# Slot 0 of the experts run among the last down products and logits, and ScalarE making expert weights' high parts from raw pieces

## The diff under test

Slot 0's row transposes stand between the last down products, and its hidden products begin before the logits of the last two tiles of tokens, which are placed inside them. Row loads of slots 2 and 3 go ahead of five of the eight pad stores. Slot 0 and 1's down products follow each other, with the other transposes halfway; the down result has two PSUM banks in turn. For every expert but the first, the casting DMA is gone: ScalarE copies each raw piece into the high part (`second_high`, `w_high`), in fixed places of its queue, and GpSimd subtracts once that piece is made. VectorE copies the token numbers ahead of the scaling. SyncE waits for the output stores at the end in place of GpSimd. The diff, with little context:

```diff
@@ -200,10 +200,10 @@
         yps = [psum[:, 2 + j, :] for j in range(BT)]
-        tails = [psum[:, b, :] for b in (5, 0, 1)]
+        tails = [psum[:, b, :] for b in (5, 7, 3)]
         tps, lps, rps = psum[:, 5, :], psum[:, 6, :], psum[:, 7, :]
         h3 = [psum[:, b, :] for b in range(2)]
-        x3, t3, y3 = psum[:, 2, :], [psum[:, 3 + b, :] for b in range(2)], psum[:, 5, :]
+        x3, t3, y3 = psum[:, 2, :], [psum[:, 3 + b, :] for b in range(2)], [psum[:, b, :] for b in (5, 7)]
...
@@ -228,10 +228,12 @@
         wraw_loaded, whi_loaded = [sems(f"w{n}raw_loaded", PIECES) for n in (1, 2)], [sems(f"w{n}hi_loaded", 2) for n in (1, 2)]
-        wlo_ready = sems("wlo_ready", 2)
+        wlo_ready, whi_made, high_step = sems("wlo_ready", 2), sems("whi_made", 2), sem("high_step")
+        all_stored = sem("all_stored")
         xr_loaded, xt_done, xthi_ready, xtlo_ready, meta_ready = sems("xr_loaded", 2), sem("xt_done"), sem("xthi_ready"), sem("xtlo_ready"), sem("meta_ready")
         h3_done, relu_ready, ht_done, hthi_ready, htlo_ready, y3_done = sem("h3_done"), sem("relu_ready"), sem("ht_done"), sem("hthi_ready"), sem("htlo_ready"), sem("y3_done")
-        y_scaled, yout_ready, y_stored = sem("y_scaled"), sem("yout_ready"), sems("y_stored", 2)
+        y3_half = sem("y3_half")
+        ytok_ready, yout_ready, y_stored = sem("ytok_ready"), sem("yout_ready"), sems("y_stored", 2)
         scatter_step = sem("scatter_step")
...
@@ -288,7 +290,7 @@
-        FIRST_PADS = 2
+        FIRST_PADS = 3
         X_PARTS, QK_PARTS = 6, 32
         def load_x(engine, k):
...
@@ -418,7 +420,7 @@
             sp.wait_ge(pads_known, 1)
-            for e in range(FIRST_PADS + 1):
+            for e in range(FIRST_PADS):
                 pad(e)
...
@@ -426,16 +428,19 @@
             load_rows(sp, 2, 0)
-            for e in range(FIRST_PADS + 1, E):
-                pad(e)
-            sp.wait_ge(pads_stored[1], 16 * (E - FIRST_PADS))
             sp.wait_ge(meta_ready, 2)
             load_rows(sp, 3, 1)
+            for e in range(FIRST_PADS, E):
+                pad(e)
             load_raw(1, 1, w2_raw, None)
                 load_raw(e, 1, w2_raw, 1)
+            stored = [sp.value_load(table[0:1, T_OUT + s:T_OUT + s + 1], min_val=16, max_val=16 * SLOTS) for s in range(2)]
+            for s in range(2):
+                sp.wait_ge(y_stored[s], stored[s])
+                sp.sem_inc(all_stored, 1)
         @block.gpsimd
...
@@ -605,9 +610,12 @@
                 for n in pieces:
-                    if n % (PIECES // 2) == 0:
-                        pool.wait_ge(whi_loaded[part][n // (PIECES // 2)], 16 * e + 16)
-                    pool.wait_ge(wraw_loaded[part][n], 16 * e + 16)
+                    if isinstance(e, int) and e == 0:
+                        if n % (PIECES // 2) == 0:
+                            pool.wait_ge(whi_loaded[part][n // (PIECES // 2)], 16 * e + 16)
+                        pool.wait_ge(wraw_loaded[part][n], 16 * e + 16)
+                    else:
+                        pool.wait_ge(whi_made[part], PIECES * e + n + 1)
                     o = s * EH + (2 * part * EW + n * CH)
...
@@ -632,16 +640,10 @@
             in_pause(FC - 1, 1, 3)
-            pool.wait_ge(h_ready, BLOCKS * FC)
-            load_hi(1, 1, 0)
             pool.wait_ge(early_stored, 16 * EARLY)
             pool.wait_ge(table_ready, 2)
-            split_lo(1, 1, 0, (0, 1))
-            pool.wait_ge(xr_loaded[0], 32)
-            pool.wait_ge(y_ready, BLOCKS * FC)
-            load_hi(1, 1, 1)
-            split_lo(1, 1, 0, (2, 3))
+            split_lo(1, 1, 0)
             split_lo(1, 1, 1)
             def scatter_out(i, s):
...
@@ -657,34 +659,22 @@
             def tile(i, s):
-                incoming = taken(i)
-                with pool.If(incoming > 0):
-                    pool.wait_ge(h3_done, 2 * i + 2)
-                    load_hi(incoming, incoming % 2, 0)
-                if s is not None:
-                    with pool.If(used > i - 1):
-                        scatter_out(i - 1, s)
+                with pool.If(used > i - 1):
+                    scatter_out(i - 1, s)
+                    incoming = taken(i)
+                    with pool.If(incoming > 0):
+                        split_lo(incoming, incoming % 2, 0)
                     half_in = taken(i - 1)
                     with pool.If(half_in > 0):
-                        pool.wait_ge(y3_done, i)
-                        load_hi(half_in, half_in % 2, 1)
-                with pool.If(incoming > 0):
-                    split_lo(incoming, incoming % 2, 0)
-                if s is not None:
-                    with pool.If(half_in > 0):
                         split_lo(half_in, half_in % 2, 1)
             used = pool.value_load(table[0:1, T_USED:T_USED + 1], min_val=E, max_val=SLOTS)
-            tile(0, None)
             with pool.Fori(0, (SLOTS - 1) // 2) as j:
                 scatter_out(SLOTS - 1, 0)
-            stored = [pool.value_load(table[0:1, T_OUT + s:T_OUT + s + 1], min_val=16, max_val=16 * SLOTS) for s in range(2)]
-            for s in range(2):
-                pool.wait_ge(y_stored[s], stored[s])
         @block.tensor
...
@@ -841,13 +831,17 @@
                     transpose_y(k, 0, tails[0], True)
+                    transpose_x(0, 0)
                 last_down(k, 2)
                 if closing:
+                    pe.wait_ge(slot_ready, k)
                     transpose_y(k, 1, tails[1], True)
                     logits(k, 0)
-                    transpose_y(k, 2, tails[2], True)
-                    logits(k, 1)
-                    logits(k, 2)
+            def last_logits():
+                logits(BLOCKS - 1, 1)
+                logits(BLOCKS - 1, 2)
             def transpose_y(k, j, into=tps, alone=False):
...
@@ -892,12 +886,6 @@
-            tokens_block(0, 0, True)
-            with pe.Fori(0, (BLOCKS - 1) // 2) as j:
-                tokens_block(2 * j + 1, 1, False)
-                tokens_block(2 * j + 2, 0, False)
-            tokens_block(BLOCKS - 1, 1, False, closing=True)
             def expert(i, part):
...
@@ -916,7 +904,7 @@
-            def expert_hidden(i):
+            def expert_hidden(i, between={}):
                 w = expert(i, 0)
...
@@ -926,10 +914,13 @@
                                              start=c == 0 and n == 0, stop=c == DC - 1 and n == 2)
-                    last.then_inc(h3_done, 1)
-            def transpose_h(i):
-                for b in range(EF // BANK):
+                        if c == DC - 1:
+                            last.then_inc(h3_done, 1)
+                        if (b, c) in between:
+                            between[b, c]()
+            def transpose_h(i, halves=range(EF // BANK)):
+                for b in halves:
                     pe.wait_ge(relu_ready, 2 * i + b + 1)
...
@@ -937,31 +928,40 @@
-            def expert_down(i):
+            def expert_down(i, r, halfway=None):
                 w = expert(i, 1)
-                pe.wait_ge(htlo_ready, 2 * i + 2)
-                wait(pe, y_scaled, i)
+                wait(pe, yout_ready, i - 1)
                 for f in range(EC):
+                    if f % (EC // 2) == 0:
+                        pe.wait_ge(htlo_ready, 2 * i + 1 + f // (EC // 2))
                     o = w + (2 * EW + f * D)
                     for n, (h, lo) in enumerate(((ht_hi, 0), (ht_hi, EW), (ht_lo, 0))):
-                        last = pe.matmul(y3, h[:, f * P:f * P + P], w_sb[:, columns(o + lo, D)],
+                        last = pe.matmul(y3[r], h[:, f * P:f * P + P], w_sb[:, columns(o + lo, D)],
                                          start=f == 0 and n == 0, stop=f == EC - 1 and n == 2)
+                    if f == EC // 2 - 1:
+                        last.then_inc(y3_half, 1)
+                        if halfway is not None:
+                            halfway()
                 last.then_inc(y3_done, 1)
-            transpose_x(0, 0)
-            expert_hidden(0)
+            tokens_block(0, 0, True)
+            with pe.Fori(0, (BLOCKS - 1) // 2) as j:
+                tokens_block(2 * j + 1, 1, False)
+                tokens_block(2 * j + 2, 0, False)
+            tokens_block(BLOCKS - 1, 1, False, closing=True)
+            expert_hidden(0, {(0, 1): lambda: transpose_y(BLOCKS - 1, 2, tails[2], True), (0, DC - 1): last_logits})
+            transpose_x(1, 1)
+            transpose_h(0)
             ranks(BLOCKS - 1)
             pe.matmul(lps[:, 0:E], ones[:, :], counts[:, BT, :], start=True, stop=True).then_inc(total_done, 1)
-            transpose_x(1, 1)
-            transpose_h(0)
             expert_hidden(1)
-            expert_down(0)
-            transpose_h(1)
+            transpose_h(1, (0,))
+            expert_down(0, 0, lambda: transpose_h(1, (1,)))
+            pe.wait_ge(slot_ready, BLOCKS)
+            expert_down(1, 1, lambda: transpose_x(2, 0))
             pe.wait_ge(table_ready, 2)
```

(83 more changed lines are left out.)

## What the kernel has to compute

```python
# q, k, v: (4, 8, 576, 64); attention that keeps the scores >= max - tau
x = attention(q, k, v)                        # -> (2304, 512) tokens
h = x @ w_in                                  # 512 -> 2048
x = (h - np.tanh(h)) @ w_out                  # 2048 -> 512
# expert layer: N = 2304 tokens, D = 512, E = 8 experts, F = 1024
logits = x @ w_gate
e_idx = np.argmax(logits, axis=1)
probs = np.exp(logits - logits.max(-1, keepdims=True))
probs /= probs.sum(-1, keepdims=True) + 1e-09
gate_w = probs[np.arange(N), e_idx]
eom = 1.0 / (1.0 + np.exp(-(x @ w_output_gate)))
for e in range(E):
    mask = e_idx == e
    h = np.maximum(x[mask] @ w1[e], 0.0)
    out[mask] = gate_w[mask, None] * eom[mask, e, None] * (h @ w2[e])
```

## Where the time went without the edit

| what | value |
|---|---|
| time, median of 3 runs | 1043.72 us (1040.44 to 1046.17) |
| time of the profiled execution | 1043.61 us |
| its span | 1042.0 us |
| TensorE busy, share of the span | 993.6 us, 95% |
| VectorE, ScalarE, GpSimd busy | 520.8, 347.9, 457.3 us |
| moved by DMA | 157.28 MB |

### Its profile

One profiled execution on the slowest core, in us unless ns is written; L12 is line 12 of the kernel. 1 busy time (PEld: TensorE's weight loads), 2 busy tenths in 40 slices (PEclk: granted clock), 3 DMA queues, 4 the chain that ended last, 5 costly groups with the idle time before them and its releaser, 6 DMA issues.

```text
span 1042.0 us, 20851 instructions
## 1 busy us (share of the span) xinstructions
PE 993.6 (95%) x6546; PEld 864.9 (83%) x6547; DVE 520.8 (50%) x1142; ACT 347.9 (33%) x651; POOL 457.3 (44%) x379
## 2 busy tenths in 40 slices
PE   4999999999999999999999999999899999999992
PEld 3888888888889899899898998997778888877781
DVE  5788888888846435435344353363413222231211
ACT  3777777777721111211211111112122222221210
POOL 4877887776302002113012021044547667575620
PEclk9999999999999999999999999998999999999997
DMA  7676556672453320200200200066697887878400
GB/s 250 225 242 230 180 179 236 234 261 63 111 181 90 111 61 1 75 17 21 71 0 30 60 0 30 1 242 233 203 361 240 279 268 247 297 247 264 144 32 20
DMA packets 62989, 157.28 MB, mean 151 GB/s; under 512 B 11102, under 2 KB 23518, under 8 KB 58720
## 3 DMA queue, kind: packets, MB, share of 16 engines
q1 hardware_dynamic: 43216, 80.35, 24.6%
q0 software_dynamic: 16992, 71.33, 18.9%
q10 hardware_dynamic: 2736, 5.00, 1.7%
HBM read 139.78 MB, written 18.19 MB: 152 GB/s over the span
## 4 chain that ended last, share of the span: by engine, by line
PE 72%; DMA 9%; issue 6%; POOL 2%; POOLq 2%; DVE 2%; ACT 1%; SPq 1%; DVEq 0%; ACTq 0%
PE psum L796 20%; PE psum L804 18%; PE psum L708 8%; PE psum L740 8%; DMA w_sb<-w_experts 7%; PE psum L722 7%; PE psum L947 4%; PE psum L927 4%; PE psum L865 1%; POOLq L656 1%; POOL w_sb L612 1%; DMA routed<-pad_rows 1%; PE psum L857 1%; POOL out L651 1%; PE psum L937 0%
## 5 line engine op out<-in xcount | busy, mean ns | idle before, releaser
L612 POOL TENSOR_TENSOR w_sb<-w_raw,w_sb 128x1024 f32 (+1 forms) x64 | 151.4, 2390 | 98.8 <-DMA w_sb<-w_experts 73.1
L1250 DVE TENSOR_TENSOR g<-psum,tanh 128x384 f32<-128x384 f32 x96 | 53.4, 557 | 204.9 <-ACT tanh L1049 204.9
L1049 ACT ACTIVATE tanh<-psum 128x384 f32<-128x384 f32 x96 | 47.2, 492 | 280.2 <-PE psum L796 280.2
L796 PE MATMUL psum<-x_hi,win_hi 128*128 128x384 f32 x384 | 132.4, 345 | 0.0
L796 PE MATMUL psum<-x_hi,win_lo 128*128 128x384 f32 x384 | 129.2, 336 | 0.0
L796 PE MATMUL psum<-x_lo,win_hi 128*128 128x384 f32 x384 | 128.9, 336 | 0.0
L927 PE MATMUL psum<-w_sb,xt_hi 128*128 (+1 forms) x368 | 120.3, 408 | 6.4 <-DVE xt_lo L1357 2.5
L991 ACT ACTIVATE prob<-psum,negmax 128x576 f32<-128x576 f32 x144 | 101.2, 740 | 57.1 <-DVE negmax L1162 57.1
L947 PE MATMUL psum<-w_sb,ht_hi 128*128 (+1 forms) x368 | 115.7, 395 | 4.5 <-DVE ht_lo L1363 3.3
L1179 DVE SCALAR_TENSOR_TENSOR prob<-psum,thr,prob 128x576 f32<-128x576 f32 x144 | 112.0, 815 | 13.2 <-ACT prob L991 4.8
L708 PE MATMUL psum<-klo,qst 128*128 128x288 f32 x320 | 102.1, 338 | 16.8 <-DVE qst L1214 12.4
(11 more groups left out here) (160 smaller groups left out, 1744.3 us busy)
## 6 DMA issues: line engine op xcount, KB each, us to landing
w_raw<-w_experts SPq DMA_DIRECT2D x64, 512.0 KB, 4.2
w_sb<-w_experts POOLq DMA_DIRECT2D x32, 1024.0 KB, 8.3
raw<-qk SPq DMA_DIRECT2D x16, 640.0 KB, 4.4
khi<-qk POOLq DMA_DIRECT2D x16, 640.0 KB, 6.9
qst<-qk POOLq DMA_DIRECT2D x16, 576.0 KB, 8.4
xr<-routed ACTq DMA_DIRECT2D x19, 257.0 KB, 5.0
raw<-q_packed SPq DMA_DIRECT2D x16, 288.0 KB, 6.2
x_t<-xpair SPq DMA_DIRECT2D x16, 288.0 KB, 2.2
```

The costliest lines, as they stand in the source:

```text
L612: pool.tensor_tensor(w_sb[:, columns(o + EW, CH)], raw_part[:, n * CH:n * CH + CH], w_sb[:, columns(o, CH)], ALU.subtract).then_inc(wlo_re ...
L796: last = pe.matmul(hps[f % 2], w[:, o:o + P], x[:, c, :], start=c == 0 and n == 0, stop=c == DC - 1 and n == 2)
```

## Expected

The prediction took TensorE to set the time from the common layer's last down products on. It summed 3.5 + 2.5 - 3.5 + 5 to 7.5 to 8 us off 1043.7, so 1036 us, range 1029 to 1042.

## Timing with the edit

The edit saved 0.84% of the run time.

| what | before | after |
|---|---|---|
| time, median (5 runs each) | 1043.72 us (1040.44 to 1046.17) | 1035.56 us (1034.37 to 1036.21) |
| ratio | | 0.9916, 95% interval 0.9893 to 0.994 |
| profiled execution, its span | 1043.61, 1042.0 us | 1036.21, 1034.6 us |
| VectorE, ScalarE, GpSimd busy | 520.8, 347.9, 457.3 us | 556.9, 400.5, 440.3 us |
| moved by DMA | 157.28 MB | 127.92 MB |

A forecast was written before the change was run, and what follows sets the result against it.

The forecast's parts named there:

- its first sentence: From the last down products of the common layer on, TensorE sets the time.
- Won at the change of stage: Around 720 us: slot 0 and logits fill each other's holes, about 3.5 us; idle times behind mostly go, about 2.5 us.
- the first part: Slot 0's hidden products: filling holes among the logits with slot 0, and slot 0 with the logits, wins about 3.5 us.
- the second part: Idle times of 1.7 us before slot 1 and about 1.6 around slot 3's rows mostly go: about 2.5 us.
- Given back: ScalarE's weight copies stand ahead of slot 2's hidden high part; TensorE waits once before slot 2's down products, about 3.5 us.
- Late weights: Idle times of 2.15 and 1.44 us near 939 and 973 us go, with perhaps 1.5 of clock and waiting: 5 us.
- The strongest way to the other side: ScalarE's copies delay several experts' relus or high parts 2 us each, clock falls: 1050 us; slower by over 0.5%: chance 0.06.

## Looking back

### Why the prediction was right in its total and wrong in its sum

The prediction was 1036 us, made of 3.5 us won at slot 0, 2.5 behind it, 3.5 given back at slot 2 and 5 won by punctual weights, which is 7.5 us. The kernel took 1035.56 us, but the sum held by luck: 5.4 us won at the end were not in it, and on the way to slot 4 the kernel lost 9.6 us where 3.5 were forecast.

**The main cause was not in the prediction at all.** The step that failed is its first sentence, that from the last down products on TensorE sets the time. Behind TensorE's last product came 17.9 us before and 12.4 us after, and these 5.4 us are three quarters of the 7.4 us by which the spans differ. GpSimd used to walk through the unused slots of its loop behind the last output scatter (1026.0 us), reading its table six times for nothing, until 1033.7 us; the change moved these reads inside the condition that the slot is used. The kernel before with that edit alone took 1035.81 us, 6.4 us less than the kernel before beside it, with a tail of 12.3 us. Its interval (0.9912 to 0.9959) and that of the whole change (0.9893 to 0.994) overlap: all the rest of the change was worth some 2 us by these ratios, which is not clear of noise. The move of the final wait to SyncE, which belongs to the same end, is not the cause: the tail is as short without it. It may be worth 1.4 us by itself, as the changed kernel with the casting DMAs put back had a tail of 10.9 us; in the changed kernel that does not show, since GpSimd's closing drain took 7.8 us there and 6.7 or less in every kernel with casting DMAs.

**Won at the change of stage, 3.5 + 2.5 us: about right in size, brought in part by other things than forecast.** Slot 0's hidden products ended 4.15 us earlier, counted from the last down products, and slot 3's began another 2.9 us earlier. The prediction said that filling slot 0 with the logits brings the first part, by closing holes that let the clock fall. The clock did matter: slot 0's hidden products took 8.2 us before, at a granted clock of 0.68 and then 0.50, and 5.8 in a run that kept 1.00. But with the logits put back ahead of slot 0 and everything else left, the time moved by 0.6 us on the changed kernel and by 0.3 on a better one (1026.50 against 1026.22), within the runs' ranges; in the profiled runs that move cost 1.55 us where the clock fell to 0.61 and nothing where it stayed at 1.00. What is left as the source is the placing of slot 0's row transposes among the down products, which removed the 1.6 us of idle time ahead of its first product; that step was not run alone. For the second part the prediction named two idle times. The one before slot 1 shrank from 1.72 to 0.45 us, but of the 1.6 us around slot 3's rows almost all stayed: the 0.69 us ahead of its transposes went, while the idle time ahead of its hidden products grew from 0.91 to 1.54. In its place 1.25 us went ahead of slot 1's down products, which it had not named.

**Given back, 3.5 us: the place was right and the size was not.** TensorE did wait for slot 2's hidden high part, behind ScalarE's eight copies (4.4 us; four copies took 3.9 us where 4.4 to 4.8 were forecast, but those of the third expert also waited for their raw pieces). But from slot 3's hidden products to slot 4's it lost 9.6 us. The lateness put VectorE's 128x2 copy of slot 4's token numbers beside GpSimd's four subtractions; it took 9.5 us, and TensorE waited another 3.1. Both waits were followed by matmuls at 1.2 GHz: the granted clock was 0.56 from 777 to 784 us, and slot 4's hidden products took 8.6 us in place of 5.9, which comes on top of the 9.6. With the high part moved ahead of four copies the kernel took 1026.22 us, 9.3 less; with the copy alone turned into a reduction it took 1031.49, 4.1 less. The copy is not new, but before it never took over 2.2 us between 765 and 1020 us. GpSimd then had pauses of 4.4 to 7.7 us ahead of each four subtractions, waiting for casting DMAs, but they do not explain it: a copy begun at 801.67 us, within GpSimd's first subtraction, ended with that one at 802.7, although the next followed at once. In the changed kernel copies were held to the end of all four, five times. Why one kernel lets the copy in behind one subtraction and the other does not stays open.

The Trainium skill's page "SBUF — State Buffer", section "Who interferes with whom", says that VectorE and GpSimd share a pair of ports, that a copy of VectorE can take a mode that needs the pair, that whoever is second blocks for the whole instruction, and that a reduction never does. The trace agrees on who is held: 9.5 us for the copy beside GpSimd, at most 0.16 us for each of 19 reductions. It differs on how long: the copy was held over four instructions of GpSimd, not over one.

**Late weights, 5 us: one of two idle times was read rightly, and the size is not settled.** From slot 4's hidden products to TensorE's end 3.9 us were won. The idle times of 2.15 and 1.44 us had gone. The first did come from GpSimd's late subtraction. The second, which the prediction put down to the same, came from an output store that took 12.0 us to land behind two casting DMAs in GpSimd's queue and held up VectorE; it went with those DMAs, so the step came out by another path. Also the wait ahead of the last down products fell from 1.66 to 1.06 us. Without the 2.7 us of low clock at its head this stretch takes 242.2 us, as it did with the high part moved ahead. But the 248.9 us of the kernel before are one profiled run: with only the unused slots skipped the same stretch took 244.1 us, and with the casting DMAs put back in the changed kernel 243.7, with a single wait ahead of the last slot, of 1.2 us near 972 and again behind an output store. So the gain is 1.5 to 6.7 us, by the run it is compared with. On net the new way of making high parts won nothing where the change put it: with the casting DMAs back the kernel took 1032.59 us, not more than the changed one. That lies in its place in the queue: with the one reordering it is 6.4 us faster than the casting DMAs. This does not weigh the two ways against each other, since the kernel with the casting DMAs back has a wait of 7.5 us of its own, behind late pad stores, that a reordering might remove too.

The strongest way to the other side, copies that hold back several experts and let the clock fall, happened once in the kernel, for 9.6 us and 2.7 of clock, and not in the loop, where TensorE had no wait of more than 0.2 us between 784 us and the last slot.

### What to carry to other kernels

Ask what each engine still does after the last product, by its sequencer's records and not by its busy time: loops with a fixed bound that skip their body still pay for every read placed outside the condition, and the slowest such engine ends the span. Before putting background work on an engine's in-order queue, look for what the bottleneck needs next from that engine and put it first; one such swap was worth about as much here as the whole change. And if a total is right, still compare stage by stage, since two terms of 5 us can cancel.

### What the runs showed of the hardware that was not expected

- A VectorE copy of 128x2 elements lasted 9.47 us beside four GpSimd subtractions of 2.4 us each; the same data moved by a reduction took 0.145 us (median of 19).
- In the changed kernel that copy was held to the end of four subtractions five times; in the kernel before it ended with the one subtraction that it had met. Why stays open.
- GpSimd's table reads took 0.29 us each, and with address arithmetic and branches the six for unused slots kept it busy for some 7 us behind the last output scatter.
- An output store by GpSimd took 12.0 us to land behind two casting DMAs of 1 MB issued just before it, and 2.6 to 2.7 us near the same place without them.
- A pad store of 257 KB took 10.5 us to land beside two casting DMAs of 1 MB each and 3.5 us without them.
- GpSimd's closing drain took 6.6 us in the kernel before and in the one with only the unused slots skipped, 6.7 us with the casting DMAs put back in the changed kernel, and 7.8 us in the changed kernel and each of its variants without them; why it differs stays open.
